# A spectral mixer ahead of two feed-forward layers: the first transform per channel on quarter tiles, the second transform ahead of a mixing product of three real products

## The edit

The first transform has no folding any more: `x` comes with 47 rows for each batch (on partitions 0 and 64), the data are the stationary operand with 64 columns (n2), one channel at a time, and the table has 48 columns (cosine and sine of 24 k1). A product so uses 47 rows and 64 columns of the array: a quarter. There are 16 rounds of 32 products. `u` then holds n2 on the partitions, one half of the channels on each row half. `dft2` comes ahead of the mixing, in plain fp32 and on row halves (64 rows), with no split of its data; its tables `f` are loaded once. The mixing uses three real products (Xr + Xi with w_i, and Xi and Xr with the sum and difference weights) instead of four. The threshold takes a ramp on ScalarE and one operation on VectorE. `idft2` runs on row halves, with a table whose signs VectorE sets.

```diff
@@ first transform, TensorE @@
-            def dft1(i, j, odds):
-                group, k = i // 2, n2_of(i) * K1
-                at = odds * group_n2(group) * K1 + i % 2 * XN * K1
-                return pe.matmul(bank[:, u_bank(group, j), at:at + k], (even, odd)[odds][i % FOLDS][0:k, j * P:(j + 1) * P],
-                                 c1s[0:k, odds, 0:k], start=True, stop=True)
...
+            def dft1(t):
+                for n in range(RCH):
+                    for b in range(BATCH):
+                        rows = slice(b * N2, b * N2 + N1)
+                        for c in range(DC):
+                            mm = pe.matmul(bank[c * N2:(c + 1) * N2, 2 * (t % 4) + b, n * 2 * K1:(n + 1) * 2 * K1],
+                                           xt[rows, t, c, n, :], c1s[rows, :], start=True, stop=True)
+                            if n == RCH - 1:
+                                mm.then_inc(dft1_done[b], 1)
+
+            for t in range(ROUNDS):
+                for i, (first, last) in enumerate(X_RANGES):
+                    if t == first:
+                        pe.wait_ge(x_in[i], 2 * 16)
+                if t >= 4:
+                    pe.wait_ge(u_act, t - 3)
+                    pe.wait_ge(u_dve, t - 3)
+                dft1(t)
@@ second transform and mixing, TensorE @@
+            def dft2(i):
+                b, k = mixing(i)
+                pe.wait_ge(f_in[f_part(2 * k + 1)], 16)
+                if i >= 1:
+                    pe.wait_ge(sx_ready, i)
+                    pe.wait_ge(xrl_ready, i)
+                for e in range(2):
+                    for part in range(2):
+                        for c in range(DC):
+                            o = bank[:, c, 0:4 * N2].rearrange("p (q e k) -> p e q k", q=2, e=2)[:, e, :, :]
+                            mm = pe.matmul(o, u[c * N2:(c + 1) * N2, b, 2 * k + e, part, :], f_of(2 * k + e, c, part),
+                                           start=(part == 0), stop=(part == 1))
+                            if e == 1 and part == 1:
+                                mm.then_inc(dft2_done, 1)
             def mix(i):
-                for e in range(2):
-                    o = bank[:, 2 * par + e, :]
-                    for c in range(DC):
-                        pe.matmul(o, uh[par][:, e, c, :], wmh[:, c, :], start=(c == 0), stop=False)
-                        pe.matmul(o, uh[par][:, e, c, :], wml[:, c, :], start=False, stop=False)
...
+                pe.wait_ge(sxh_ready, i + 1)
+                if i >= 2:
+                    pe.wait_ge(pa_taken, i - 1)
+                o = bank[:, pa_bank(i), 0:DIM]
+                for c in range(DC):
+                    pe.matmul(o, sxh[par][:, c, :], wh[:, 0, c, :], start=(c == 0), stop=False)
+                    pe.matmul(o, sxh[par][:, c, :], wl[:, 0, c, :], start=False, stop=False)
+                pe.wait_ge(sxl_ready, i + 1)
+                for c in range(DC):
+                    mm = pe.matmul(o, sxl[par][:, c, :], wh[:, 0, c, :], start=False, stop=(c == DC - 1))
+                mm.then_inc(pa_done, 1)
+                pe.wait_ge(xrh_ready, i + 1)
+                pe.wait_ge(xrl_ready, i + 1)
+                if i >= 2:
+                    pe.wait_ge(z_ready, i - 1)
+                for part, w, q in ((0, 2, 1), (1, 1, 0)):
+                    o = bank[:, pb_bank(i), part * DIM:(part + 1) * DIM]
                     for c in range(DC):
+                        pe.matmul(o, xrh[par][:, c, q, :], wh[:, w, c, :], start=(c == 0), stop=False)
+                        pe.matmul(o, xrh[par][:, c, q, :], wl[:, w, c, :], start=False, stop=False)
                     for c in range(DC):
+                        mm = pe.matmul(o, xrl[par][:, c, q, :], wh[:, w, c, :], start=False, stop=(c == DC - 1))
+                mm.then_inc(mixed, 1)
...
             def idft2(i):
+                for n, hl in enumerate((0, 1, 0)):
+                    if n == 2:
+                        pe.wait_ge(ysl_ready, i + 1)
+                    for part, table in enumerate((rt, it[par])):
+                        for e in range(2):
+                            rows = slice(e * N2, (e + 1) * N2)
+                            data = y_of(y_lo, i) if n == 2 else ysh[par]
+                            mm = pe.matmul(bank[:, 4 + e, 0:DIM], table[rows, hl, :], data[rows, part, :],
+                                           start=(n == 0 and part == 0), stop=(n == 2 and part == 1))
...
+            dft2(0)
+            pe.wait_ge(wm_hi, 1)
+            pe.wait_ge(wm_lo, 1)
+            for i in range(MIX):
+                if i + 1 < MIX:
+                    dft2(i + 1)
+                if i >= 2:
+                    idft2(i - 2)
+                mix(i)
@@ ScalarE @@
+            for i in range(MIX):
+                if i >= 1:
+                    take_mix_ramp(i - 1)
+                if i + 1 < MIX:
+                    copy_xr(i + 1)
+                    x_high(i + 1)
                 if i >= 2:
                     copy_v(i - 2)
                 if i >= 1:
                     ys_high(i - 1)
+                if i + 1 < MIX:
+                    sx_high(i + 1)
@@ VectorE @@
+            for i in range(MIX):
+                if i >= 1:
+                    take_z(i - 1)
+                    sign_table(i - 1)
+                    threshold(i - 1)
+                if i + 1 < MIX:
+                    sum_x(i + 1)
+                    x_low_mix(i + 1)
+                take_pa(i)
```

More of the change, by code:

```diff
@@ L118, in mixer_program @@
         assert r.at <= w1_at
[L119 to L127, removed]
         r = Region(w1_at)
@@ L131, in mixer_program @@
         assert r.at <= small_at
+        early = Region(v_at)
+        xt = early.place("xt", [P, ROUNDS, DC, RCH, N2], fp32)
+        early = Region(w1_at + 11 * WCH * 4)
+        assert early.at >= v_at + ROUNDS * DC * RCH * N2 * 4
+        f1 = early.place("f1", [P, 1 + F_SPLIT, 2, N2], fp32)
+        assert early.at <= w1_at + WCOLS * 4
         small = Region(small_at)
@@ L136, in mixer_program @@
         sine_table = small.place("sine_table", [P, 1], fp32)
[L137 to L153, removed]
@@ L154, in mixer_program @@
-        assert f.at <= nc.sbuf_usable_end
+        neg_lam = small.place("neg_lam", [P, 1], fp32)
+        c1s = small.place("c1s", [P, 2 * K1], fp32)
+        assert small.at <= work_at
+        w = Region(work_at)
+        wh = w.place("wh", [P, 3, DC, DIM], f32r)
+        wl = w.place("wl", [P, 3, DC, DIM], f32r)
+        xh_at = w.at
+        idle = Region(xh_at).place("idle", [P, 2 * P], fp32)
+        xrh = [w.place(f"xrh{i}", [P, DC, 2, P], f32r) for i in range(2)]
+        xrl = [w.place(f"xrl{i}", [P, DC, 2, P], f32r) for i in range(2)]
@@ new lines, in mixer_program @@
+        sx, sxl = zip(*[twice(w, f"sx{i}", [P, DC, P]) for i in range(2)])
+        sxh = [w.place(f"sxh{i}", [P, DC, P], f32r) for i in range(2)]
+        z_at = w.at
+        wraw = Region(z_at).place("wraw", [P, 4, DC, DIM], fp32)
+        z = [w.place(f"z{i}", [P, 2, DIM], fp32) for i in range(2)]
+        ramp, ysh = zip(*[twice(w, f"ramp{i}", [P, 2, DIM]) for i in range(2)])
+        fixed_at = w.at
+        consts = w.place("consts", [P, 2 * DIM + 4 * P + 16], fp32)
+        bias = consts[:, 0:2 * DIM].rearrange("p (r n) -> p r n", r=2)
@@ new lines, in mixer_program @@
+        rt_raw = consts[:, 2 * DIM:2 * DIM + 2 * P].rearrange("p (h n) -> p h n", h=2)
+        it_raw = consts[:, 2 * DIM + 2 * P:2 * DIM + 4 * P].rearrange("p (h n) -> p h n", h=2)
+        sgn = consts[:, 2 * DIM + 4 * P:]
+        rt = Region(fixed_at + 2 * DIM * 4).place("rt", [P, 2, P], f32r)
+        it = [w.place(f"it{i}", [P, 2, P], f32r) for i in range(2)]
+        f2 = w.place("f2", [P, 1 + K1 - F_SPLIT, 2, N2], fp32)
+        c2s = [w.place(f"c2s{i}", [P, GROUP * HALF], fp32) for i in range(2)]
@@ L156, in mixer_program @@
+        assert w.at <= nc.sbuf_usable_end
         PAIR, ONE = [P, 2, TOK], [P, TOK]
@@ L173, in mixer_program @@
         r = Region(work_at)
[L174 to L181, removed]
+        xs = [r.place(f"xs{i}", [P, DC, SPILL], fp32) for i in range(3)]
+        assert r.at <= xh_at
+        r = Region(xh_at)
+        xs += [r.place(f"xs{i}", [P, DC, SPILL], fp32) for i in range(3, 6)]
+        assert r.at <= z_at
+        r = Region(z_at)
+        xs += [r.place(f"xs{i}", [P, DC, SPILL], fp32) for i in range(6, SBUF_X)]
+        assert r.at <= fixed_at
         r = Region(v_at)
@@ L266, in mixer_program, with f_of, f_part @@
         yt_ready, stored = [sem("yt_ready0"), sem("yt_ready1")], [sem("stored0"), sem("stored1")]
[L269 to L288, removed]
+        def f_of(slot, c, part):
+            t, at = (f1, slot) if slot < F_SPLIT else (f2, slot - F_SPLIT)
+            return t[c * N2:(c + 1) * N2, 0:at + 2:at + 1, part, :]
+        def f_part(slot):
+            return [first <= slot < last for first, last in F_PARTS].index(True)
         def unit(i):
```

(105 more changed lines are left out.)

348 lines of the change are left out of this document (130 added, 218 removed).

## The computation

```python
X = np.fft.rfft(x, axis=1)                 # x: (2, 3008, 256)
Xr, Xi = (X.real.astype(np.float32), X.imag.astype(np.float32))
Yr = Xr @ w_r - Xi @ w_i + b_r
Yi = Xr @ w_i + Xi @ w_r + b_i
lam = 0.01
Yr = np.sign(Yr) * np.maximum(np.abs(Yr) - lam, 0.0)
Yi = np.sign(Yi) * np.maximum(np.abs(Yi) - lam, 0.0)
Y = Yr.astype(np.float64) + 1j * Yi.astype(np.float64)
y = np.fft.irfft(Y, n=x.shape[1], axis=1)
...
x = _moe_ref(x=x, **moe_kwargs)            # h = x @ w_in; g = h * cos(h); g @ w_out
return _moe2_ref(x=x, **moe2_kwargs)       # h = x @ w_in; g = h * clip(h + 3, 0, 6) / 6; g @ w_out
```

## The kernel as it stood

| | |
|---|---|
| time, median of 3 runs | 1140.34 us (1140.28 to 1142.4) |
| the profiled execution's span | 1138.3 us |
| PE busy | 1133.1 us, 100% of the span, 5350 matmuls |
| DVE, ACT, POOL busy | 808.3, 874.6, 787.4 us |
| the chain that ended last | PE 99%, DMA 1% |
| of the chain, the feed-forward lines L766, L744 | 42%, 36% |
| granted TensorE clock | 9 tenths or more in all 40 slices |

### Its profile

The page is one execution under the profiler, slowest core; times in us unless marked ns, Lnnn a source line. Parts: engine busy times, 40 slices in busy tenths (PEclk is TensorE's granted clock), DMA queues, the critical chain, the costliest instruction groups (busy, mean ns, idle before and its releaser), DMA issues.

```text
span 1138.3 us, 16265 instructions
## 1 busy us (share of the span) xinstructions
PE 1133.1 (100%) x5350; PEld 960.6 (84%) x5350; DVE 808.3 (71%) x1122; ACT 874.6 (77%) x1457; POOL 787.4 (69%) x644
## 2 busy tenths in 40 slices
PE   9999999999999999999999999999999999999998
PEld 9888899888888888888888888888888888888898
DVE  7777756888888888888888887755555556555544
ACT  5777777778889888888889888767667677676665
POOL 0677687877868768768668999857557558557554
PEclk9999999999999999999999999999999999999999
DMA  9476465010020020020021210100200200200100
GB/s 353 131 218 183 149 203 196 15 55 2 1 74 1 1 75 1 1 75 1 21 73 56 90 60 1 38 37 1 71 4 1 75 1 1 70 1 1 38 1 33
DMA packets 44829, 68.47 MB, mean 60 GB/s; under 512 B 3513, under 2 KB 26777, under 8 KB 44746
## 3 DMA queue, kind: packets, MB, share of 16 engines
q1 hardware_dynamic: 44602, 67.31, 17.6%
q10 hardware_dynamic: 144, 0.12, 0.0%
HBM read 43.04 MB, written 24.48 MB: 59 GB/s over the span
## 4 chain that ended last, share of the span: by engine, by line
PE 99%; DMA 1%; DVE 0%; SPq 0%; issue 0%
PE banks L766 42%; PE banks L744 36%; PE banks L702 3%; PE banks L722 3%; PE banks L673 2%; PE banks L616 2%; PE banks L621 2%; PE banks L617 2%; PE banks L576 2%; PE banks L640 1%; PE banks L637 1%; DMA xb<-in_x 1%; PE banks L643 0%; PE banks L655 0%; PE banks L656 0%; PE banks L658 0%
## 5 line engine op out<-in xcount | busy, mean ns | idle before, releaser
L1626 POOL TENSOR_TENSOR gb_lo<-gb,gbh 128x512 fp32r<-128x512 f32 (+1 forms) x352 | 467.1, 1338 | 262.0 <-ACT gbh L1123 259.4
L1123 ACT ACTIVATE gbh<-gb 128x512 fp32r<-128x512 f32 (+1 forms) x352 | 218.8, 621 | 72.4 <-DVE gb L1364 59.2
L766 PE MATMUL banks<-gb_lo,w1h 128*128 128x512 f32 (+1 forms) x704 | 272.8, 387 | 0.0
L766 PE MATMUL banks<-gbh,w1h 128*128 128x512 f32 (+1 forms) x704 | 272.7, 387 | 0.0
L766 PE MATMUL banks<-gbh,w_lo 128*128 128x512 f32 (+1 forms) x704 | 272.7, 387 | 0.0
L1364 DVE SCALAR_TENSOR_TENSOR gb<-gb,banks 128x512 f32<-128x512 f32 (+1 forms) x144 | 97.0, 674 | 134.3 <-ACT gb L1116 134.3
L766 PEld LDWEIGHTS banks<-gb_lo,w1h 128*128 128x128 f32 x704 | 132.2, 188 | 25.9
L766 PEld LDWEIGHTS banks<-gbh,w_lo 128*128 128x128 f32 x704 | 132.2, 188 | 25.8
L766 PEld LDWEIGHTS banks<-gbh,w1h 128*128 128x128 f32 x704 | 132.2, 188 | 25.6
L1110 ACT ACTIVATE gb<-gb,half_pi 128x512 f32<-128x512 f32 x160 | 115.2, 720 | 33.8 <-DVE gb L1351 33.2
L744 PE MATMUL banks<-th,sh 128*128 128x512 f32 (+1 forms) x352 | 136.6, 388 | 0.0
(11 more groups left out here) (133 smaller groups left out, 2151.1 us busy)
## 6 DMA issues: line engine op xcount, KB each, us to landing
t<-x_spill SPq DMA_DIRECT2D x20, 512.0 KB, 4.8
w<-in_w_ff SPq DMA_DIRECT2D x32, 256.0 KB, 3.7
v<-y_spill SPq DMA_DIRECT2D x24, 260.0 KB
dbs<-in_db SPq DMA_DIRECT2D x24, 256.0 KB, 2.7
y_spill<-y SPq DMA_DIRECT2D x24, 256.0 KB, 2.3
xb<-in_x SPq DMA_DIRECT2D x11, 512.0 KB, 9.4
x_spill<-yt SPq DMA_DIRECT2D x10, 512.0 KB, 3.3
out_y<-yt SPq DMA_DIRECT2D x10, 512.0 KB, 3.1
```

The lines of the kernel that those rows point to most:

```text
L766: mm = pe.matmul(bank[:, y_bank(tile) + c, 0:w], wt[:, at:at + P], a[:, 0:w], start=(p == 0 and e == 0 and n == 0), stop=(p == PAIRS - 1 a ...
L1123: act.activation(gbh[n % RING_H][:, 0:w], gb[n % RING_G][:, 0:w], ACT.Copy).then_inc(b_gh, 1)
L1626: pool.tensor_tensor(gbl[n % RING_G][:, 0:w], gb[n % RING_G][:, 0:w], gbh[n % RING_H][:, 0:w].bitcast(fp32), ALU.subtract).then_inc(b_gl, 1)
```

## A guess before measuring

TensorE was taken to bound the kernel everywhere. 1140.3 + 12 (first transform) + 3 (filling) - 2 (iterations) - 3 (waits at the start) = about 1150 us, range 1129 to 1182 us; slower 0.65.

## Timing with the edit

The changed kernel takes 1163.49 us (median of 4 runs, 1163.44 to 1164.18) against 1140.57 us: slower, ratio 1.02, 95% interval 1.0186 to 1.0215. The profiled execution took 1164.18 us, its span is 1162.4 us.

A forecast was written before the change was run, and what follows sets the result against it.

The forecast's parts named there:

- the iterations: Second stage: 4.75 us an iteration against 4.83 before, a gain of 2 us over 24 iterations.
- the overlap of the four quarters of the array: First transform on TensorE: 57 us in a row; partial overlap assumed, about 36 us against 23, a loss of 12.
- the input in place near 24 us: Strongest way to the other side: full overlap, first stage ends with input, iteration 4.4 us, kernel about 1128; faster 0.30.
- The filling of the chain: Before the first mixing product: transform, sum, split and GpSimd's low part cost about 3 us more.
- waits at the start that go: Kernel start: waits for folding and for the late constants disappear, 3 us off.
- 2.1 us for the mixing: Iteration on TensorE: eighteen mixing products take 2.1 us.
- 0.9 us for the second transform with overlap: Iteration on TensorE: sixteen fp32 records of row halves take 0.9 us if halves overlap, 1.8 if not.
- the inverse 0.7: Iteration on TensorE: twelve inverse products take 0.7 us or 1.4 us.
- the changes between them: Iteration on TensorE: changes of tiling cost perhaps 0.3 us.
- The loop through VectorE and ScalarE: Iteration: 512 wide pieces near 0.69 us each, together about 4.4 us, so little below that can be had.
- a time half-way between overlap and none: Iteration on TensorE: 4.0 to 5.6 us depending on whether row halves overlap; 4.75 us taken.

## Afterwards

### Why the prediction was wrong

The direction was right, the size was not: 1150 us was forecast with a range up to 1182 us, and the kernel took 1163.5 us, a loss of 22.9 us where 9.7 were forecast. Two terms were off, in opposite directions: what comes ahead of the mixing loses 38.7 us where 12 were forecast, and the iterations give back 15.6 us where 2 were forecast. That the time still lies in the range is luck: two misses of 27 and 14 us partly cancel.

**The main cause of the loss: in the first transform TensorE waits for its own instructions.** This is the step that failed. The prediction priced the first transform by TensorE's own work alone: it held that the overlap of the four quarters of the array decides, and took 36 us, a loss of 12. It had no term for the supply of instructions. The transform took 56 us with its pauses. The overlap came in full: a record takes 0.027 to 0.029 us, 1024 records are 29.4 us of work. But 1024 records with their weight loads are 2048 instructions, five times those of before, fetched in blocks of 16 KB (127 records) over the same DMA engines that carry the input, and those are busy up to 52 us. TensorE stood still 23.5 us between blocks, and the trace shows exactly one such packet of instructions for each of the five pauses, landing 1.3 to 1.8 us before the next block began. It is not the data: with all rounds reading the input of round 0, and no wait for the rest, the pauses added up to 29.4 us and the kernel took 1165.8 us. It is the DMA engines' load: when the later loads were put off, 508 records ran without a pause while the engines were mostly free, and a pause of 2.5 us came back with the loads. Before the change a record took 0.112 us, so a block lasted 14 us and no pause for instructions shows, with the DMA engines as busy.

**The loads made it worse, which the prediction did not look at.** It had the input in place near 24 us. Each load now writes to 48 partitions and gets 165 GB/s, where the kernel before got 398. With loads of 128 partitions in one DMA (a third more bytes) the rate is 422 GB/s, the pauses fall to 11.9 us and the time to 1146.7 us: 16.8 of the 22.9 us. So the slow loads make most of the loss, but through the instructions that wait with them, and not through the input's own arrival (3.3 us of waits). A contiguous source changed nothing (1164.3 us); two loads of 64 partitions of the same bytes took 1165.5 us.

**The clock.** In the first transform TensorE falls to half rate, 1.2 GHz. In the changed kernel the first two second transforms take 2.08 us each and the first iteration's mixing 4.14 us (67.77 to 71.91), against 1.16 and 2.35 us later: some 3.6 us. This profile records 1.0 all the same; in the kernel whose loads fill 128 partitions the same durations stand beside a recorded 0.50. The prediction had no term for it. The pauses alone are not the reason: where one run of 54.9 us had no pause, the second transforms behind it took 2.08 us too. What the low clock costs within the first transform is not shown. Idle products that brought the full clock back for a part of it left the time at 1147.3 to 1147.6 us, but they took 16 to 19 us themselves. While the loads run, quicker records would probably only have lengthened the pauses; for the last 307 records, 8.55 us behind the loads, the full clock could save some 4 us, an estimate from 0.0135 us a record in a kernel with idle products.

**The filling of the chain and the start.** The prediction had 3 us for the filling. From the last record to the first mixing product it took 7 us (60.8 to 67.8 us: copy 0.7, two transforms at the low clock 4.1, one wait for VectorE of 2.2 us). It also took 3 us off for waits at the start that go. No row had shown these: the kernel before waited 0.7 us for folding, and the changed one waits 3.3 us for its input.

**The iterations gained far more than forecast.** The prediction took 4.75 us a period and a gain of 2 us in all. It is 4.15 us, a gain of 15.6 us. The parts on TensorE were nearly right: 2.1 us for the mixing is 2.35, 0.9 us for the second transform with overlap is 0.91, the inverse 0.7 is 0.89; the changes between them cost about 0.1 us each, some 0.4 us in all where 0.3 was allowed without a row. Two steps failed. The loop through VectorE and ScalarE at 4.4 us was too long: pieces of 512 columns follow at 0.59 us, not at the 0.69 us that one lasts, since the durations overlap; a sum of durations is an upper bound. And a time half-way between overlap and none was taken where there was full overlap: with the products of one row half in a row the period is 4.69 us and the kernel 14.9 us slower.

In sum: +26.0 us of pauses (23.5 for instructions, 3.3 for input, less 0.7 before), +5.7 us for more records (29.4 against 23.7), +6.9 us from the last record to the mixing (7.0 against 0.1, partly the clock): the 38.7 us; and 15.6 us back. The Trainium skill, in "Runtime: NRT & Kernel Launch", section "Instruction fetch mechanics", says that instructions come in blocks of 16 KiB, 256 of them, and that the cost is mostly hidden. The trace agrees with the block. It does not agree with the rest where instructions take 0.014 us each and the DMA engines are full: 4.6 to 6.9 us a block.

No version tried was faster than the kernel before. The lowest, with loads of 128 partitions and later ones put off, took 1145.8 us, 5.3 us more. The pauses left in it are 8.4 us, and the low clock lasts until 52 us.

### What to carry to other kernels

Count the instructions of a stage beside its columns: where tiles of the array make a product very short, the supply of instructions sets the pace, and it shares the DMA engines with your loads; pauses called "issue" at equal numbers of records are its mark, and a packet of the instruction queue in each of them confirms it. Look at how many partitions one transfer covers before counting on its rate: half of them gave half. And take the distance of starts, not durations, for chains on VectorE and ScalarE as well as on TensorE.

### What the hardware showed that was not expected

- Neighbouring products on different quarters of the array come every 0.027 us at the low clock and (64 records in 1.15 us, the last lasting 0.30) every 0.0135 us at the full one; on the same quarter every 0.084 us, at the low clock.
- Transfers to 48, 64, 112 and 128 partitions moved 165, 225, 280 and 422 GB/s with the DMA engines' share at 1.0 each time: a full share says nothing of the bytes.
- An instruction packet of 16 KB took 0.9 to 1.6 us on the DMA engines. It started 1.1 us after the block of records before it began where the engines were mostly free, and 6.1 to 7.9 us after it at 165 GB/s of bulk loads.
- TensorE busy without a pause for 54.9 us with products of 47 rows and 48 columns was still followed by products at half rate (0.21 us for 256 columns until 70 us, then 0.12): being busy did not bring the full clock there.
